# A chain of three networks on one core: where the single token block stands in the last stage

## The diff under test

In the fourth stage the four pairs come first and the single block last. The single block's four results are then made one after another, each over all eight tiles, and each is copied and stored when it is done; before, every tile went into all four results, which ended together. The last three sums of the third stage stand ahead of the split of tile 4 in VectorE's order, where two splits stood ahead of them. The blocks of the fold's weights are loaded in another order, in groups with semaphores of their own; the PSUM banks of the products shift by four; and the tile that shares its buffer with the operand T2 is number 7 in place of number 6. The declarations of semaphores are left out of the diff.

```diff
@@ -124,7 +124,7 @@
-ORDER4 = [(None, 0, k) for k in range(F2)] + [(p, n, k) for p in range(BLOCK_PAIRS) for n in OPS for k in range(4)]
+ORDER4 = [(p, n, k) for p in range(BLOCK_PAIRS) for n in OPS for k in range(4)] + [(None, 0, k) for k in range(F2)]
 TILES4 = len(ORDER4)
 AT4 = {tile: e for e, tile in enumerate(ORDER4)}
 RAW4, PARTS4 = 8, 10
@@ -209,10 +209,11 @@
         res_b = [a_sb, r, g, raw[:, 6, :]]
-        raw4 = [x_raw[:, n, :] for n in range(4)] + [raw[:, n, :] for n in range(4, 8)]
+        raw4 = [x_raw[:, n, :] for n in range(4)] + [raw[:, n, :] for n in (4, 5, 7, 6)]
         parts4 = ([data_parts[n][:, k] for n in OPS[:3] for k in range(2)] + [X[:, k] for k in range(KT)])
         parts4_32 = ([data_parts32[n][:, k] for n in OPS[:3] for k in range(2)] + [X32[:, k] for k in range(KT)])
         y11, y21, y12, y22 = res_a[0][0:2], res_a[0][2:4], res_a[1][0:2], res_a[1][2:4]
+        y_single = [a_sb, r, g, raw4[0]]
         stats = sb("stats", [P, 2, 3, 8], F32)
         half_pi = sb("half_pi", [P, 1], F32)
...
@@ -352,7 +356,7 @@
             return (7 * g + OPS.index(n) + 4) % 8
         def bank4(p, n, m):
-            return 2 * ((7 * p + OPS.index(n)) % 4) + m
+            return (2 * ((7 * p + OPS.index(n)) % 4) + m + 4) % 8
         block = ctx.enter_context(nc.Block())
@@ -527,7 +531,7 @@
                         sp.wait_ge(data_lo, 2 * 7 * BLOCK_PAIRS)
                         for i in range(2):
                             sp.wait_ge(u_stored[i], 16 * F2 // 2)
-                    if e == 6:
+                    if e == 7:
                         sp.wait_ge(ut2_stored, 16 * 4 * BLOCK_PAIRS)
                 else:
                     sp.wait_ge(tile_lo, e - RAW4 + 1)
@@ -551,7 +555,7 @@
                 if pair is None and k == F2 - 1:
                     for d in range(KT):
                         sp.wait_ge(y_first, d + 1)
-                        sp.dma_start(tok(outT[d * P:(d + 1) * P, :], 0), (y12 + y22)[d]).then_inc(y_first_stored, 16)
+                        sp.dma_start(tok(outT[d * P:(d + 1) * P, :], 0), y_single[d]).then_inc(y_first_stored, 16)
                 if pair is None or k < 3:
                     return
                 for m in range(2):
@@ -891,28 +895,35 @@
                 return parts(out, weight(FOLD_AT[blk][k // 2], k % 2 * 256 + m * P),
                              (parts4[e % PARTS4][:, 0, :], parts4[e % PARTS4][:, 1, :]), first, last)
-            def single_block(k):
-                pe.wait_ge(tile_lo, k + 1)
+            def single_block():
+
                 for d in range(KT):
-                    if k == 0 and d == 0:
-                        pe.wait_ge(fold_landed, 16 * 8)
-                        pe.wait_ge(c21_done, GROUPS3 - 1)
-                    if k == 0 and d == 1:
-                        pe.wait_ge(p1_kept, GROUPS3)
-                    if k == 0 and d == 2:
-                        pe.wait_ge(sum_u2, GROUPS3)
-                    if k == 0 and d == 3:
-                        pe.wait_ge(c11_done, GROUPS3)
-                    m = use_tile(k, acc[:, d, :], A11 + 2 * (d // 2) + k // 4, d % 2, k % 4, k == 0, k == F2 - 1)
-                m.then_inc(tile_mm, 1)
+                    if d == 0:
+                        pe.wait_ge(fold_a21_landed, 16 * 2)
+                        pe.wait_ge(ysum_v, 2 * BLOCK_PAIRS)
+                    elif d == 2:
+                        pe.wait_ge(ysum_u3, 2 * BLOCK_PAIRS)
+                    for k in range(F2):
+                        e = AT4[None, 0, k]
+                        if d == 0:
+                            pe.wait_ge(tile_lo, e + 1)
+                        m = use_tile(e, acc[:, d, :], A11 + 2 * (d // 2) + k // 4, d % 2, k % 4, k == 0, k == F2 - 1)
+                    m.then_inc(single_mm, 1)
             def product4(p, n):
                 if p == 0 and n == 1:
+                    pe.wait_ge(fold_landed, 16 * 4)
+                    pe.wait_ge(c21_done, GROUPS3 - 1)
+                    pe.wait_ge(p1_kept, GROUPS3)
+                elif p == 0 and n == 6:
+                    pe.wait_ge(sum_u2, GROUPS3)
+                    pe.wait_ge(c11_done, GROUPS3)
+                elif p == 0 and n == 2:
+                    pe.wait_ge(fold_second_landed, 16 * 4)
+                    pe.wait_ge(sum_u3, GROUPS3)
+                elif p == 0 and n == 5:
                     pe.wait_ge(c21_done, GROUPS3)
-                    pe.wait_ge(fold_sums_landed, 16 * 6)
-                elif p == 0 and n == 2:
-                    pe.wait_ge(y_first, KT)
                 elif p > 0 and n == 1:
                     pe.wait_ge(ysum_v, 2 * p)
                 elif p > 0 and n == 6:
@@ -923,6 +934,8 @@
                     pe.wait_ge(y21_done, 2 * p)
                 elif n == 7:
                     pe.wait_ge(yp1_kept, 2 * p + 2)
+                    if p == 0:
+                        pe.wait_ge(fold_third_landed, 16 * 4)
                 elif n == 3:
                     pe.wait_ge(ysum_u2, 2 * p + 2)
                     if p == 0:
@@ -936,11 +949,10 @@
                         last = use_tile(e, PS[:, bank4(p, n, m), :], FACTOR[n], m, k, k == 0, k == 3)
                     last.then_inc(tile_mm, 1)
-            for k in range(F2):
-                single_block(k)
             for p in range(BLOCK_PAIRS):
                 for n in OPS:
                     product4(p, n)
+            single_block()
         @block.scalar
         def _(act):
@@ -1203,22 +1215,24 @@
                 if gr == GROUPS3 - 4:
                     act.wait_ge(product_mm, made(gr - 1, 4))
-                    for blk in (A11, A12):
+                    for blk in (A11, S2):
                         for h in range(2):
                             load_fold(h, blk, fold_landed)
                 if gr == GROUPS3 - 3:
-                    for blk in (A21, A22):
+                    for blk in (A12, S1):
                         for h in range(2):
-                            load_fold(h, blk, fold_landed)
+                            load_fold(h, blk, fold_second_landed)
                 if gr == GROUPS3 - 2:
-                    for blk in (S1, S2, S3):
+                    for blk in (S3, A22):
                         for h in range(2):
-                            load_fold(h, blk, fold_sums_landed)
+                            load_fold(h, blk, fold_third_landed)
             act.wait_ge(product_mm, made(GROUPS3 - 1, 1))
             for h in range(2):
                 load_fold(h, S4, fold_s4_landed)
+            for h in range(2):
+                load_fold(h, A21, fold_a21_landed)
             def tile_split_hi(e):
@@ -1233,10 +1247,14 @@
                 p, n, k = ORDER4[e]
                 if p is None and k == F2 - 1:
-                    act.wait_ge(tile_mm, e + 1)
-                    act.wait_ge(ua_stored[1], 4 * 16 * 2 * BLOCK_PAIRS)
+
+                    act.wait_ge(ut1_stored, 16 * 4 * BLOCK_PAIRS)
+                    act.wait_ge(u21_done, 4 * BLOCK_PAIRS)
+                    act.wait_ge(ut3_stored, 16 * 4 * BLOCK_PAIRS)
+                    act.wait_ge(tile_lo, TILES4 - F2 + 1)
                     for d in range(KT):
-                        nc.scalar.copy((y12 + y22)[d], acc[:, d, :]).then_inc(y_first, 1)
+                        act.wait_ge(single_mm, d + 1)
+                        nc.scalar.copy(y_single[d], acc[:, d, :]).then_inc(y_first, 1)
                 if n == 1 and k == 3:
                     act.wait_ge(tile_mm, e + 1)
                     if p == 0:
@@ -1679,7 +1697,7 @@
                         nc.vector.tensor_tensor(y11[m], y11[m], bank, ALU.add).then_inc(y11_done, 1)
                     elif n == 5:
                         if p == 0 and m == 0:
-                            dve.wait_ge(y_first_stored, 16 * KT)
+                            dve.wait_ge(ua_stored[1], 4 * 16 * 2 * BLOCK_PAIRS)
                         elif m == 0:
                             dve.wait_ge(y12_stored, 2 * 16 * p)
                         nc.vector.tensor_tensor(y12[m], y21[m], bank, ALU.add).then_inc(ysum_v, 1)
@@ -1699,12 +1717,12 @@
             for e in range(TILES4 + PARTS4):
                 if e >= PARTS4:
                     add_y(e - PARTS4)
-                if 4 <= e < TILES4:
-                    tile_split_lo(e)
-                if e == 5:
+                if e == 4:
                     u_t3(4 * BLOCK_PAIRS - 1)
                     u_t2(4 * BLOCK_PAIRS - 1)
                     u_t4(4 * BLOCK_PAIRS - 1)
+                if 4 <= e < TILES4:
+                    tile_split_lo(e)
 def kernel(q, k, v, moe_w_in, moe_w_out, moe2_w1, moe2_w2, moe2_w3, moe2_w_out):
```

More of the change, by code:

```diff
@@ L302, in build @@
         fold_landed = sem("fold_landed")
-        fold_sums_landed = sem("fold_sums_landed")
+        fold_second_landed = sem("fold_second_landed")
+        fold_third_landed = sem("fold_third_landed")
         fold_s4_landed = sem("fold_s4_landed")
+        fold_a21_landed = sem("fold_a21_landed")
```

(1 more changed line is left out.)

## What the kernel has to compute

```python
def _attn_ref(q, k, v):                  # 8 batches, 8 heads, 576 tokens, 64 wide; chunks of 64 tokens
    scores = scale * np.matmul(q_c, k_c.transpose(0, 1, 2, 4, 3))
    scores = scores - np.max(scores, axis=-1, keepdims=True)
    attn = np.exp(scores)
    attn = attn / (np.sum(attn, axis=-1, keepdims=True) + 1e-09)
    return np.matmul(attn, v_c)

def _moe_ref(x, w_in, w_out):            # x: 4608 x 512; w_in: 512 x 2048; w_out: 2048 x 512
    h = x @ w_in
    g = h * np.cos(h)
    return g @ w_out

def _moe2_ref(x, w1, w2, w3, w_out):     # w1, w2: 512 x 1024; w3: 1024 x 1024; w_out: 1024 x 512
    a = x @ w1
    b = x @ w2
    h = a * b @ w3
    return h @ w_out
```

## The kernel as it stood

| | before |
|---|---|
| median of 3 runs | 1423.71 us (1423.26 to 1423.9) |
| the profiled execution's own time | 1423.01 us |
| its span | 1421.2 us |
| TensorE matmuls busy | 1404.8 us (99%) |
| VectorE busy | 987.1 us (69%) |
| ScalarE busy | 717.0 us (50%) |
| mean DMA rate | 146 GB/s |
| chain that ended last | TensorE 97% |

### Profiler output for the unedited kernel

How to read it: one execution, slowest core, us unless ns; L and a number is a source line. 1 busy time by engine, 2 the same in 40 slices (tenths; PEclk the granted TensorE clock), 3 DMA queues, 4 the chain that set the end, 5 groups by cost and what they waited for, 6 DMA issues and landing times.

```text
span 1421.2 us, 21286 instructions
## 1 busy us (share of the span) xinstructions
PE 1404.8 (99%) x8256; PEld 1152.1 (81%) x8256; DVE 987.1 (69%) x1620; ACT 717.0 (50%) x1166; POOL 0.3 (0%) x5
## 2 busy tenths in 40 slices
PE   6999999999999999999999999999999999999998
PEld 5778888888888888888888888888888888888887
DVE  7777666676876767767677543367878878767775
ACT  5677756666767667676666554230202020144442
POOL 0000000000000000000000000000000000000000
PEclk9999999999999999999999999999999999999999
DMA  7721202222424223223322265552534434977773
GB/s 289 244 91 46 75 23 75 96 108 80 149 83 148 104 82 134 112 97 121 117 105 97 80 251 193 178 173 96 191 113 152 160 118 163 327 274 255 249 249 128
DMA packets 91221, 206.92 MB, mean 146 GB/s; under 512 B 8944, under 2 KB 10992, under 8 KB 90352
## 3 DMA queue, kind: packets, MB, share of 16 engines
q1 hardware_dynamic: 86640, 195.07, 38.9%
q10 hardware_dynamic: 4480, 10.49, 2.1%
HBM read 121.63 MB, written 83.89 MB: 145 GB/s over the span
## 4 chain that ended last, share of the span: by engine, by line
PE 97%; DVE 1%; DMA 1%; ACT 1%; issue 0%; DVEq 0%; SPq 0%
PE banks L678 32%; PE banks L679 31%; PE banks L680 31%; PE banks L737 2%; PE banks L718 1%; DMA raw<-w_out 0%; DVE weights L1259 0%; DMA raw<-w 0%; ACT L1010 0%; DVE stats L1288 0%; ACT weights L949 0%; ACT r_buf L1010 0%; DVE g_buf L1380 0%; DVE stats L1299 0%; DVE weights L1267 0%
## 5 line engine op out<-in xcount | busy, mean ns | idle before, releaser
L678 PE MATMUL banks<-x_parts,weights 128*128 128x512 f32 x868 | 342.1, 394 | 1.5 <-DVE g_buf L1380 1.4
L680 PE MATMUL banks<-x_parts,weights 128*128 128x512 f32 x868 | 338.1, 390 | 0.0
L679 PE MATMUL banks<-x_parts,weights 128*128 128x512 f32 x868 | 338.0, 389 | 0.0
L678 PE MATMUL banks<-hidden_parts,weights 128*128 128x512 f32 x692 | 269.3, 389 | 0.1
L679 PE MATMUL banks<-hidden_parts,weights 128*128 128x512 f32 x692 | 269.2, 389 | 0.0
L680 PE MATMUL banks<-hidden_parts,weights 128*128 128x512 f32 x692 | 269.2, 389 | 0.0
L678 PEld LDWEIGHTS banks<-x_parts,weights 128*128 128x128 f32 x868 | 162.9, 188 | 39.3 <-DVE g_buf L1380 2.3
L680 PEld LDWEIGHTS banks<-x_parts,weights 128*128 128x128 f32 x868 | 163.0, 188 | 34.1
L679 PEld LDWEIGHTS banks<-x_parts,weights 128*128 128x128 f32 x868 | 163.0, 188 | 32.6
L1380 DVE TENSOR_TENSOR g_buf<-r_buf,banks 128x512 f32<-128x512 f32 x144 | 99.0, 688 | 94.0 <-ACT r_buf L1010 91.8
L678 PEld LDWEIGHTS banks<-hidden_parts,weights 128*128 128x128 f32 x692 | 129.9, 188 | 27.6 <-issue 0.5
(11 more groups left out here) (132 smaller groups left out, 1669.3 us busy)
## 6 DMA issues: line engine op xcount, KB each, us to landing
ready_weights<-ready_unit SPq DMA_DIRECT2D x48, 512.0 KB, 2.7
kq_buf<-kq SPq DMA_DIRECT2D x34, 512.0 KB, 4.3
weights<-ready_weights SPq DMA_DIRECT2D x32, 512.0 KB, 3.2
x_raw<-u_ops SPq DMA_DIRECT2D x56, 256.0 KB, 3.4
raw<-u_ops SPq DMA_DIRECT2D x56, 256.0 KB, 3.8
x_raw<-x_ops SPq DMA_DIRECT2D x19, 512.0 KB, 4.1
v_buf<-vT SPq DMA_DIRECT2D x34, 256.0 KB, 3.6
weights<-ready_weights ACTq DMA_DIRECT2D x16, 512.0 KB, 6.8
```

Of the source, the lines that this page charges most:

```text
L678: nc.tensor.matmul(out, w_h, x_h, start=first, stop=False)
L679: nc.tensor.matmul(out, w_h, x_l, start=False, stop=False)
L680: return nc.tensor.matmul(out, w_l, x_h, start=False, stop=last)
```

## Forecast, written ahead of the run

TensorE was taken to bound the fourth stage, its 768 matmuls running without a gap; stalls of about 2.9 us less 0.8 us of tail made it 2.1 us slower, 1425.8 us, range 1422.8 to 1428.2.

## On the chip

The edit hardly moved the run time (+0.19%).

| | before | after |
|---|---|---|
| median | 1423.32 us (1422.98 to 1423.9, 18 runs) | 1426.11 us (1425.37 to 1427.11, 18 runs) |
| ratio | | 1.0019, 95% interval 1.0013 to 1.0025 |
| profiled execution's own time, span | 1423.01 us, 1421.2 us | 1426.31 us, 1424.5 us |
| first matmul of the fourth stage to the first copy or addition behind the last matmul | 174.28 us | 177.75 us |
| from there to the end of the span | 3.86 us | 2.99 us |

What follows compares the result with a forecast made beforehand.

Steps and rivals of the forecast that it cites:

- 1.5 us at tile 4: Start of fourth stage: three subtractions go ahead of tile 4's split, ready near 1250.0 us, wanted at 1248.5: 1.5 us stall.
- 1.0 us more at tile 6: Fourth stage: tile 6, loaded behind the third stage's last store, ready at 1253.7 us, wanted at 1252.7: 1.0 us more.
- 0.4 us at tile 8: Fourth stage: tile 8, loaded behind a burst of loads, may cost 0.4 us.
- 0.8 us of tail: After the last matmul: one ScalarE copy replaces two VectorE additions, one store in flight, not two: about 0.7 to 1.0 us gained.
- No matmul is added: Fourth stage: the change keeps all 768 TensorE matmuls, 0.227 us apart before, so gain can come only from the tail.
- The weight loads and the single block's start cost nothing: Fourth stage: reordered weights are in place before their products, the single block's eight tiles can be split ahead; nothing counted.

## Review

### Why the prediction was right, and where its sum was off

It forecast 2.1 us slower, made of stops of 2.9 us at the start of the fourth stage (1.5 us at tile 4, 1.0 us more at tile 6, 0.4 us at tile 8) less 0.8 us of tail; 2.8 us slower was measured, and the trace has a stage longer by 3.47 us and a tail shorter by 0.87 us. The path and the sign were right; the term for tile 6 was 0.7 us too small. That the forecast time, 1425.8 us, lies 0.3 us from the measured 1426.11 us is partly luck: the 0.4 us for tile 8 did not come and filled part of what tile 6 lacked, and the three runs from which the forecast started lie 0.4 us above the median of the 18.

The main cause is the start of the stage. A tile of a pair feeds six matmuls, 1.36 us, where a tile of the single block fed twelve, 2.72 us. With the pairs first, the stage wants its tiles twice as fast from the first moment, but tile 6 is still loaded behind the last operand store of the third stage, and its split is done at 1255.2 us, 3.3 us after a stage without stops would want it. That is nearly all of the 3.47 us by which the stage grew; the stop at tile 4, for the three sums, lies inside this wait. Both waits have to go: with tiles 6 to 11 loaded earlier and the three sums behind four splits, all else as changed, no stop was left, the stage took 174.28 us as before, and the kernel 1422.77 us.

Point by point:

- *No matmul is added, the tail gains 0.7 to 1.0 us.* Right: 0.87 us, one copy of 0.59 us in place of two additions, and one store at the end.
- *Tile 4 waits 1.5 us for the three sums put ahead of its split.* The stop is there, 1.48 us idle, 1.72 us lost by the starts of the matmuls, the slower first one behind the stop included. But it is no cost of its own while tile 6 is late: with the sums alone put back behind the splits, the kernel took 1429.24 us, 3.1 us more. The sums lead to the stores, and the stores to tile 6's load, so the time that was not spent at tile 4 was spent at tile 6, and more. Only once tiles 6 and 7 were loaded early was the stop at tile 4 all that was left (1424.56 us).
- *Tile 6 costs 1.0 us more.* The mechanism was right, and this term was mis-sized: 1.70 us. The forecast took 2.5 us from the issue of the load to the tile's cast, read from the kernel before; after the change, right behind three stores issued within 1.5 us, it took 3.35 us.
- *Tile 8 costs 0.4 us.* It cost nothing, neither in the changed kernel nor with tiles 6 and 7 loaded early: the stops ahead of it had already given it its time.
- *The weight loads and the single block's start cost nothing.* Right: both were as changed in the run with tiles 6 to 11 loaded earlier and the sums behind four splits, in which TensorE had no stop.
- *Chances of 0.04 for faster, 0.64 for the same and 0.32 for slower.* The prediction does not say how far "the same" reaches. The measured change is 0.19%, a small slowdown, but clear of the noise: its 95% interval is 1.0013 to 1.0025.

The Trainium skill says on the page DMA: Bandwidth & Descriptors, section Rules for kernel authors, that a DMA should be issued early and its semaphore waited for late, so that its fixed cost overlaps with compute. The runs agree: the load of tile 6 alone, moved ahead, gave 0.7 us of the 2.8 us back (1425.42 us), that of tile 7 with it 1.6 us (1424.56 us); counted from each one's own runs of before it is 0.9 and 1.8 us.

### What to carry to other kernels

When work is reordered so that the first tiles of a stage are used up faster, work out for each of the first tiles when it is wanted and when its load can be issued, not only when its split is due: the first tile that has to wait for the stage before sets the loss, and stops ahead of it are only part of the same wait. Removing the first stop in a trace may gain nothing or lose, if what ends the second one comes later by it. Bring such loads ahead of the last stores first, if need be by moving an operand off the buffer that they need; only then does the order of the splits pay.

### What the runs showed of the hardware that was not expected

With the three sums put back behind two splits (1429.24 us), TensorE made one stop of 4.05 us. Seven matmuls about 0.43 us apart followed it, with the granted clock at 0.50 for the first 3 us (0.61 over 4 us), and then 0.23 us again at 1.00; they cost 1.5 us beyond the stop. In the changed kernel two stops of 1.48 and 1.43 us, with 2.9 us of matmuls between them, left the granted clock at 1.00. The spacing of 0.43 us is about that of the lower level, 1.2 GHz, beside 0.227 us at 2.4 GHz. The Trainium skill, on the page TensorE: Matmul & The Clock Gate, Part 1, says that the array's clock has these two states, and that the lower one is what an engine that has idled comes back to; the run with the long stop agrees. So the order that the change chose, with the sums ahead and the wait broken in two, saved some 1.4 us that one long wait cost behind its stop: that run's stage is 2.26 us longer, its tile 6 only 0.89 us later.

The same load of 256 KB took 2.5 us from its issue to its cast in the kernel before, 2.7 us in the runs where tile 7 was loaded by itself, 3.35 us right behind three stores in the changed kernel, and 3.05 us, also right behind three stores, with the sums put back behind the splits. What makes the difference was not tried.
